# Summing both heads of a pair in rows 0 to 63, with a copy to rows 64 to 127

**Profile.** One profiled execution on the slowest core, in us unless ns is written; L12 is line 12 of the kernel. 1 busy time (PEld: TensorE's weight loads), 2 busy tenths in 40 slices (PEclk: granted clock), 3 DMA queues, 4 the chain that ended last, 5 costly groups with the idle time before them and its releaser, 6 DMA issues.

```text
span 638.6 us, 11176 instructions
## 1 busy us (share of the span) xinstructions
PE 626.0 (98%) x3269; PEld 532.1 (83%) x3269; DVE 465.0 (73%) x796; ACT 349.1 (55%) x698; POOL 443.3 (69%) x475
## 2 busy tenths in 40 slices
PE   7899999999999999999999999999999999999998
PEld 4489999999999988888878888788888888888876
DVE  3799999999999976464646766754665678778660
ACT  3689999999999964323335434343332244352341
POOL 3798889898898786666766767756665876867000
PEclk9989999999999999999999999999999999999999
DMA  8845364464643512333232332232330000000001
GB/s 323 305 112 164 101 160 127 121 159 108 168 127 91 208 34 67 99 95 91 89 89 97 99 99 99 99 100 99 97 94 7 1 1 16 34 28 8 34 33 50
DMA packets 26121, 62.75 MB, mean 98 GB/s; under 512 B 3696, under 2 KB 9840, under 8 KB 26096
## 3 DMA queue, kind: packets, MB, share of 16 engines
q1 hardware_dynamic: 24368, 59.30, 31.1%
q10 hardware_dynamic: 1728, 3.15, 1.3%
HBM read 46.51 MB, written 4.72 MB: 80 GB/s over the span
## 4 chain that ended last, share of the span: by engine, by line
PE 76%; DVE 11%; issue 6%; POOL 4%; ACT 2%; DVEq 0%; POOLq 0%; ACTq 0%
PE banks L590 8%; PE banks L605 7%; PE banks L606 7%; PE banks L607 7%; PE banks L620 6%; PE banks L575 6%; PE banks L621 6%; PE banks L622 6%; PE banks L558 3%; PE banks L562 3%; DVE probs_tl L1078 3%; DVE neg_max L1058 3%; PE banks L742 2%; PE banks L740 2%; PE banks L741 2%
## 5 line engine op out<-in xcount | busy, mean ns | idle before, releaser
L1453 POOL TENSOR_SCALAR probs<-probs,row_inv 128x768 f32<-128x768 f32 x96 | 87.5, 912 | 25.2 <-DVE row_inv L1072 24.2
L1078 DVE TENSOR_TENSOR probs_tl<-banks,probs_th 128x384 fp32r<-128x384 f32 x192 | 97.5, 548 | 5.7 <-ACT probs_th L857 4.5
L857 ACT CAST probs_th<-banks 128x384 fp32r<-128x384 f32 x192 | 82.8, 483 | 18.9 <-PE banks L575 16.7
L1058 DVE TENSOR_REDUCE neg_max<-banks 128x1 f32<-128x768 f32 x96 | 90.7, 945 | 2.0 <-PE banks L562 2.0
L846 ACT ACTIVATE probs<-banks,neg_max 128x768 f32<-128x768 f32 x96 | 88.0, 917 | 3.0 <-DVE neg_max L1058 2.3
L1052 DVE TENSOR_TENSOR gl<-gate,gh 128x512 fp32r<-128x512 f32 x48 | 40.8, 850 | 60.6 <-ACT gh L831 60.6
L1436 POOL TENSOR_TENSOR downl<-gelu_raw,downh 128x512 fp32r<-128x512 f32 x48 | 77.1, 1606 | 4.0
L1434 POOL TENSOR_SCALAR downh<-gelu_raw 128x512 fp32r<-128x512 f32 x48 | 31.5, 655 | 69.3 <-PE banks L622 69.3
L575 PE MATMUL banks<-ident,probs 128*128 128x128 f32 x576 | 79.5, 274 | 0.0
L1426 POOL TENSOR_TENSOR upl<-gelu_raw,uph 128x512 fp32r<-128x512 f32 x48 | 70.4, 1466 | 7.4 <-ACT uph L819 7.1
L620 PE MATMUL banks<-gh,downh 128*128 128x512 f32 x192 | 74.9, 390 | 0.5 <-POOL downl L1436 0.5
(11 more groups left out here) (165 smaller groups left out, 1398.5 us busy)
## 6 DMA issues: line engine op xcount, KB each, us to landing
gelu_raw<-w_gelu SPq DMA_DIRECT2D x48, 512.0 KB, 3.5
ln_raw<-w_ln SPq DMA_DIRECT2D x8, 512.0 KB, 4.4
pair_t<-q_t SPq DMA_DIRECT2D x4, 768.0 KB, 8.6
pair_t<-k_t SPq DMA_DIRECT2D x4, 768.0 KB, 10.8
v_raw<-v_r SPq DMA_DIRECT2D x16, 192.0 KB, 2.4
out<-gelu_raw ACTq DMA_DIRECT2D x12, 256.0 KB, 2.0
kq_raw<-k_t SPq DMA_DIRECT2D x14, 192.0 KB, 3.3
kq_raw<-q_t SPq DMA_DIRECT2D x14, 192.0 KB, 3.3
```

Source lines behind the costliest of these rows:

```text
L1058: nc.vector.tensor_reduce(out=neg_max[:, col], in_=scores[n % 2], op=ALU.max, axis=mybir.AxisListType.XY, negate=True).then_inc(max_done, 1)
L1078: nc.vector.tensor_tensor(probs_tl[half % 2][at], pt_bank(n, c).rearrange("p (t s) -> p t s", t=CH), probs_th[half % 2][at].bitcast(F32), ...
L1453: nc.gpsimd.tensor_scalar(tile, tile, row_inv[:, n % NP:n % NP + 1], 1.0, ALU.mult, ALU.mult).then_inc(norm_done, 1)
```

**Timings so far.**

- median of 3 runs: 641.23 us (641.23 to 641.72)
- profiled execution: 640.66 us, span 638.6 us
- granted TensorE clock, mean: 0.997
- busy, share of the span: PE 98%, DVE 73%, POOL 69%, ACT 55%
- attention turns in the span: about 45 to 240 us

**Computes.**

```
def _attn_ref(q, k, v, centroids):              # q, k, v: 2 x 8 heads x 768 x 64, fp32
    # nearest of 16 centroids (cosine) for every query and key
    mask = q_assign[:, :, :, None] == k_assign[:, :, None, :]
    scores = where(mask, (q @ k.T) / sqrt(64), -1e9)
    attn = softmax(scores)
    return attn @ v

def reference(q, k, v, centroids, moe_*, moe2_*):
    x = attention output, heads joined: 1536 tokens x 512
    h = x @ w_in                                # 512 x 2048
    x = (h * sigmoid(1.702 * h)) @ w_out        # 2048 x 512
    h = x @ w_in2                               # 512 x 1024
    solu = h * softmax(h)
    return (layernorm(solu) * g_ln) @ w_out2    # 1024 x 512
```

**Patch.** V's high part now takes columns 0 to 63 and its low part columns 64 to 127 for both heads of a pair, so that the high rows of head_out are rows 0 to 63 for both. ScalarE always copies rows 64 to 127 to rows 0 to 63 of low_part. VectorE adds in rows 0 to 63: for the first head into x_sums as before, for the second head in place, over low_part. ScalarE copies that sum (x_second) to rows 64 to 127 of x_sums, at the start of the step at whose end it casts x_sums to xh, and the cast waits for this copy by a new semaphore, x_moved.

```diff
@@ -224,6 +224,7 @@
         head_done = two_sems("head_done")
         x_low_v_done = sem("x_low_v_done")
         x_done = sem("x_done")
+        x_moved = sem("x_moved")
         xh_done = sem("xh_done")
         xl_done = sem("xl_done")
 
@@ -860,17 +861,24 @@
             def x_of_low_v(it, n):
                 j, half = n // QT, n // CH
                 act.wait_ge(head_done[j], it * 2 + half % 2 + 1)
-                nc.scalar.copy(low_part[D * j:D * j + D, :],
-                               head_out[D * (1 - j):D * (1 - j) + D, :]).then_inc(x_low_v_done, 1)
+                nc.scalar.copy(low_part[0:D, :], head_out[D:P, :]).then_inc(x_low_v_done, 1)
+
+            def x_second(it, half):
+
+                act.wait_ge(x_done, it * 4 + 2 + half + 1)
+                nc.scalar.copy(x_flat[D:P, bass.ds(x_tokens(it, half * CH), HALF)], low_part[0:D, :]
+                               ).then_inc(x_moved, 1)
 
             def x_high(it, half):
 
-                act.wait_ge(x_done, it * 4 + 2 + half + 1)
+                act.wait_ge(x_moved, it * 2 + half + 1)
                 nc.scalar.copy(xh_flat[:, bass.ds(x_tokens(it, half * CH), HALF)],
                                x_flat[:, bass.ds(x_tokens(it, half * CH), HALF)]).then_inc(xh_done, 1)
 
             def attention_turn(it, steps=STEPS, last=False, drain=False):
                 for n in range(steps):
+                    if n in X_STEPS and exists(it, n, STEPS, STEPS):
+                        x_second(it - 1, X_STEPS.index(n))
                     if exists(it, n, TURN_LAG, STEPS) and not (drain and n >= TURN_LAG):
                         turned_high(*lagged(it, n, TURN_LAG, STEPS))
                     if not drain:
@@ -1080,9 +1088,9 @@
 
             def x_sum(it, n):
                 j, half = n // QT, n // CH
-                rows, at = slice(D * j, D * j + D), bass.ds(x_tokens(it, n), HALF)
+                total = low_part[0:D, :] if j else x_flat[0:D, bass.ds(x_tokens(it, n), HALF)]
                 low_parts_copied = it * 4 + half + 1 if isinstance(it, int) else dve.to_reg(it * 4 + half + 1)
-                nc.vector.tensor_tensor(x_flat[rows, at], head_out[rows, :], low_part[rows, :], ALU.add
+                nc.vector.tensor_tensor(total, head_out[0:D, :], low_part[0:D, :], ALU.add
                                         )._wait_ge(x_low_v_done, low_parts_copied).then_inc(x_done, 1)
 
             def attention_turn(it, steps=STEPS, drain=False):
@@ -1397,12 +1405,12 @@
 
                     pool.wait_ge(head_done[j], it * 2)
                 carry_waits()
-                nc.gpsimd.tensor_scalar(v_parts[j][:, :, j, :], v_raw[j][:], 1.0, 1.0, ALU.mult, ALU.mult
+                nc.gpsimd.tensor_scalar(v_parts[j][:, :, 0, :], v_raw[j][:], 1.0, 1.0, ALU.mult, ALU.mult
                                         ).then_inc(v_high_done, 1)
 
             def v_low(it, j):
                 pool.wait_ge(v_high_done, it * 2 + j + 1)
-                nc.gpsimd.tensor_tensor(v_parts[j][:, :, 1 - j, :], v_raw[j][:], v_parts[j][:, :, j, :].bitcast(F32),
+                nc.gpsimd.tensor_tensor(v_parts[j][:, :, 1, :], v_raw[j][:], v_parts[j][:, :, 0, :].bitcast(F32),
                                         ALU.subtract).then_inc(v_low_done, 1)
 
 
```

**After the run.** Change in run time: +0.30%.

The change made the kernel slower by 0.3%: 643.70 us median of 7 runs (642.13 to 644.12) against 641.71 us median of 7 for the kernel before; ratio 1.0030, 95% interval 1.0018 to 1.0041. That is 2.0 us, where 0.7 us was forecast.

The account below looks back on a forecast made before the run. The prediction took TensorE, VectorE and ScalarE together to bound the attention turns. Its terms, +0.3 us in the turns and +0.4 us at the end of attention, summed to +0.7 us, 641.9 us; range 640.7 to 643.7.

Parts of the forecast that it names:

- The change removes nothing; the sums keep their cost.: Attention turns: low copies and sums keep count, shapes and engines; TensorE's 8.2 us of waits for VectorE's sums stay.
- VectorE's register work: Attention sums: a faster end would need less VectorE register work for changing row addresses, under 1 us; faster 0.08.
- ScalarE's idle time takes nearly all of the added copies, 0.3 us leak out.: Attention turns: two copies, 0.96 us per turn of about 25 us, meet 1.6 to 2.2 us idle; +0.3 us in all.
- 0.48 us forecast: Each added 64x384 ScalarE copy: about 0.48 us, 16 in all, about 7.7 us of ScalarE work.
- At the end of attention downl comes 0.5 us later and TensorE stands 0.4 us.: End of attention: the added copy stands ahead of the last xh cast, delaying downl and the down matmul; +0.4 us.
- Slower if ScalarE's 93% leaves no local slack: half of 7.7 us comes through, 645.1.: Strongest way to the other side: ScalarE lacks local slack, half of 7.7 us reaches TensorE, 645.1 us; slower 0.30.
- +0.3 and +0.4 us: Terms of the sum: 0.3 us leaking out inside the attention turns, 0.4 us TensorE standing at the end of attention.

**Why the prediction was wrong in its parts, though its range held the time.**

**The main cause.** The kernel became slower because the added ScalarE copies stand where ScalarE had almost no idle time left, and cost more than the rest of the change saves on VectorE. Without its ScalarE copy the change took 638.6 us where the kernel before took 642.0: the part on VectorE saves 3.4 us. With the copy it took 643.7: the copy costs 5.1 us, or 5.4 if each time is set against the kernel before as measured beside it (+2.0 and -3.4). What is left is the loss of 2.0 us. Per turn of attention, one of eight stretches of 12 steps, these are 25.79 us before, 25.38 without the copy, 26.02 with it.

**"The change removes nothing; the sums keep their cost."** This step failed, by 3.4 us. In the kernel before, VectorE ran the turns with hardly a gap (127.99 us busy of 130), and the second head's two sums in rows 64 to 127 took more of it than their own time. For one of them 1.57 us went by from the start of the row maximum ahead of it to the start of the low part behind it, against 1.33 for the first head's sum of the same shape in rows 0 to 63; for the other, with a small instruction on either side, 0.97 us went by from the start of the one ahead to the low part, against 0.60. With all sums in rows 0 to 63 it is 1.33 to 1.34 and 0.60 us for both heads. That is 0.23 + 0.37 = 0.60 us of VectorE's time a turn; the turn became 0.41 us shorter, and there TensorE, busy without a gap and alone in the chain of waits, sets it. The Trainium skill has the rule for it (VectorE: DVE Perf Modes, section "Two Vector instructions with no wait between them"): an instruction whose input starts in another group of 32 partitions than the input last read from the same memory is held until all earlier ones have finished; the page calls this a model. This case's trace agrees: the sum in rows 64 to 127 starts 0.03 us after the end of the maximum, which read rows 0 to 127, and the low part 0.04 us after the sum's; the same sum in rows 0 to 63 starts 0.08 us before. The prediction named VectorE's register work as the only source of a saving and put it under 1 us. The trace of before speaks against that source: the first head's sum also has a destination that changes with the turn, and it overlaps.

**"ScalarE's idle time takes nearly all of the added copies, 0.3 us leak out."** This step failed by more than a factor of ten: 5.1 us. The size of the copy was right (0.48 us forecast, 0.51 measured, 0.53 with its gaps), but not the idle time. The forecast spread it over a turn. These are ScalarE's five waits for TensorE in one turn of before (start, us, instruction, idle ahead of it in brackets):

```profile
113.03 0.86 ACT L857 CAST probs_th<-banks 128x384 fp32r<-128x384 f32 x2 [0.17 <-PE banks L575]
...
119.53 0.86 ACT L857 CAST probs_th<-banks 128x384 fp32r<-128x384 f32 x2 [0.23 <-PE banks L575]
...
126.00 0.86 ACT L857 CAST probs_th<-banks 128x384 fp32r<-128x384 f32 x2 [0.20 <-PE banks L575]
128.25 0.86 ACT L857 CAST probs_th<-banks 128x384 fp32r<-128x384 f32 x2 [0.48 <-PE banks L575]
...
134.62 0.86 ACT L857 CAST probs_th<-banks 128x384 fp32r<-128x384 f32 x2 [0.49 <-PE banks L575]
```

The two of 0.48 and 0.49 us stand at the second and fifth step. In the 19 us between the fifth step and the second of the next turn, where the copies were put, there were 0.17 + 0.23 + 0.20 = 0.60 us for 1.06 us of work. And this holds only at the old length of a turn. In the change without its copy, with the turn shortened to 25.38 us, that stretch shows no such wait at all; these two are the only ones of a turn:

```profile
128.37 0.86 ACT L859 CAST probs_th<-banks 128x384 fp32r<-128x384 f32 x2 [0.49 <-PE banks L577]
...
134.75 0.86 ACT L859 CAST probs_th<-banks 128x384 fp32r<-128x384 f32 x2 [0.49 <-PE banks L577]
```

From there the copies add 26.02 - 25.38 = 0.64 us a turn. After the change VectorE waits for ScalarE's tiles 26 times between 60 and 240 us instead of 5. That ScalarE was then full in this stretch is shown by two more copies a turn, of 0.42 us each, placed right behind the added ones: 0.79 of their 0.84 us came through. That the place decides is shown by moving the two casts to xh of each turn, with all of the change's work kept: at the ends of the first and fourth step, just ahead of the two waits of 0.49 us, the kernel took 640.9 us; at the ends of the second and fifth, just behind them, 646.0. With the added copy moved from the start of its step to right ahead of the cast to xh the change took 646.9 us, and VectorE stood 0.61 us for one tile; but about half of what that added to a turn (0.24 of 0.49 us) is the cast's own wait for the copy.

**"At the end of attention downl comes 0.5 us later and TensorE stands 0.4 us."** downl is the low rest of one unit of the first MLP's second matrix (w_out), made by GpSimd. This step failed in its reading. After the change a downl did end late, at 253.85 us, but the down matmul which was said to need it started at 253.00. GpSimd is one unit ahead: that downl belongs to the next down product, at 258.57 us. TensorE's down products are 1.30 us late at 247.56 us and 1.43 us late at 258.57 (246.26 and 257.14 before): 0.1 us, not 0.4.

**"Slower if ScalarE's 93% leaves no local slack: half of 7.7 us comes through, 645.1."** The rows read give 18.20 us busy of 20, 91%. This was the mechanism that came true, with 5.1 us of the 7.7 coming through, two thirds instead of half, but the saving on VectorE hid it. That a copy of the same size put alone into the kernel before also took 645.1 us is chance: it is 3.1 us more than the 642.05 us measured beside it, where 3.9 were forecast. That the copy costs 3.1 us there and not 5.1 fits the idle time: 1.06 us of work less the 0.60 us idle in the stretch is 0.46 us a turn, and the turn grew by 0.42, from 25.79 to 26.21 us.

**The sum.** +0.3 and +0.4 us, 641.9 us, was forecast; -3.4 and +5.1 us, 643.7 us, was measured (the two parts give 1.7 us; the direct comparison 2.0). The range up to 643.7 us held the median by its edge, and that was luck: two missed terms, each several times the forecast's whole sum, had opposite signs.

What stays open: V's new column order and the sum in place were not tried apart. That the turn gains only 0.41 us from 0.60 us of VectorE's time fits TensorE being without a gap; how much more VectorE's part would give under a faster TensorE was not tried. The turns account for 7 x 0.41 = 2.9 of the 3.4 us and 7 x 0.64 = 4.5 of the 5.1; the rest was not traced.

**What to carry to other kernels.**

Read an engine's idle time where the added work will stand, not over the whole loop: of 1.6 us a turn in which ScalarE waited, 0.6 us lay in the stretch that got the copies, and none once the rest of the change had shortened the turn. A small instruction on half of the partitions can cost more than its duration if it starts at another partition than its neighbours, here 0.23 and 0.37 us more; compare start to start with the row ahead and behind it. And where a change has two parts, look for the one that was not meant: moving work off the high rows was worth 3.4 us, and paying for it with copies on ScalarE, in the stretch where it was full, lost 5.1.

**What the runs showed of the hardware.**

- VectorE's 64x384 sum on rows 64 to 127 between instructions on 128 rows is overlapped by neither: 1.57 us instead of 1.34 from the start of the instruction ahead of it to the start of the one behind. With two small instructions around it the low part behind starts 0.97 us after the first of them instead of 0.60.
- ScalarE shows the same pattern. In the change with one more copy behind each added one, the added copy, which writes rows 64 to 127, starts 0.03 us after the end of the instruction before and lets the next one start only 0.02 us after its own end (116.47, 0.51 us, the next one at 117.00), while the copy of rows 0 to 63 onto themselves (117.00, 0.51 us) let the next one start at 117.42, 0.09 us before its end: 0.53 against 0.42 us for the same 64x384 elements. A copy of rows 64 to 127 onto themselves, in the kernel before with that copy alone, takes 0.54 us from start to start (88.70 to 89.24), so it is not the move between partitions.
- TensorE's mean granted clock between 34 and 38 us was 0.50 to 0.81 in seven of the eight profiled executions and 1.00 in one. Even so the turns kept their length in each: only their start moved, by up to 1.8 us (the first sum of the second head at 59.26 to 61.09 us).
